# Moving the transposes of the two hidden halves within each expert tile

## What was changed

In each tile after the first, the four transposes of the first hidden half are put ahead of the last three products of the second half upwards. The second half's transposes are put behind the first eight products of the way down. The orders of ScalarE and VectorE are changed along with it; the work itself is the same.

```diff
@@ -1234,13 +1234,14 @@
 
                 if s is not None:
                     act.wait_ge(down_ready, j)
-                round_w(range(0, 3))
+                round_w(range(0, 2))
                 relu(j, 0)
+                round_w(range(2, 3))
+                round_hT(j, 0)
+                relu(j, 1)
+                round_xT(j + 1)
                 round_w(range(3, 4))
-                relu(j, 1)
-                round_hT(j, 0)
                 round_hT(j, 1)
-                round_xT(j + 1)
                 round_w(range(4, weights.CHUNKS))
 
             groups(act, group)
@@ -1488,9 +1489,9 @@
 
                 split_w(weights.DVE_CHUNKS[0:2])
                 split_hT(j, 0)
+                split_xT(j + 1)
                 split_w(weights.DVE_CHUNKS[2:3])
                 split_hT(j, 1)
-                split_xT(j + 1)
                 next_ids(j + 2, entry(dve, COLUMN + 2 + j, 0, E * NT))
                 next_gate_ids(j + 1, entry(dve, COLUMN + 1 + j, 0, E * NT))
                 split_w(weights.DVE_CHUNKS[3:])
@@ -1501,8 +1502,8 @@
                 split_w = lambda chunks: [weights.subtract(dve, V, 1, weights.size, c) for c in chunks]
                 split_w(weights.DVE_CHUNKS[0:1])
                 split_hT(1, 0)
+                split_xT(2)
                 split_hT(1, 1)
-                split_xT(2)
                 columns()
                 next_ids(3, entry(dve, COLUMN + 3, 0, E * NT))
                 next_gate_ids(2, col + 2)
@@ -1676,12 +1677,16 @@
                     weights.wait_split(pe, s)
                 pe.wait_ge(xT_split, j + 1)
                 up(off, 0, range(DC)).then_inc(up_ready, 1)
-                up(off, 1, range(DC)).then_inc(up_ready, 1)
+                up(off, 1, range(DC - 1))
                 transpose_h(j, 0)
+                up(off, 1, range(DC - 1, DC)).then_inc(up_ready, 1)
                 transpose_rows(j + 1)
+                pe.wait_ge(o_ready, j)
+                pe.wait_ge(hT_high, HALVES * j + 1)
+                down(o_ps, off, 0, ((hT_h, 0), (hT_h, 1)))
                 transpose_h(j, 1)
-                pe.wait_ge(o_ready, j)
-                down_half(o_ps, j, off, 0)
+                pe.wait_ge(hT_split, HALVES * j + 1)
+                down(o_ps, off, 0, ((hT_l, 0),))
                 down_half(o_ps, j, off, 1).then_inc(down_ready, 1)
 
             groups(pe, group)
```

## The program it belongs to

```python
h = x @ w_in
g = np.where(h > 0.0, h, np.exp(np.minimum(h, 0.0)) - 1.0)
x = g @ w_out                                    # (2304, 512), w_in (512, 2048)
...
expert_idx = np.argmax(logits, axis=1)           # 8 experts
for e in range(E):
    mask = expert_idx == e
    h = np.maximum(x[mask] @ w1[e], 0.0)         # w1[e] (512, 1024)
    out[mask] = gate_w[mask, None] * (h @ w2[e]) # w2[e] (1024, 512)
```

## Baseline

| | before |
|---|---|
| median of the timed runs | 1290.4 us |
| the profiled execution | 1287.68 us |
| its span in the trace | 1286.0 us |
| mean granted TensorE clock | 0.991 |
| TensorE matmul (PE) busy | 1224.3 us, 95% |
| TensorE weight load (PEld) busy | 1074.1 us, 84% |
| VectorE (DVE) busy | 882.8 us, 69% |
| ScalarE (ACT) busy | 691.7 us, 54% |
| GpSimd (POOL) busy | 420.2 us, 33% |

### Profiler output for the unedited kernel

One profiled execution on the slowest core, in us unless ns is written; L12 is line 12 of the kernel. 1 busy time (PEld: TensorE's weight loads), 2 busy tenths in 40 slices (PEclk: granted clock), 3 DMA queues, 4 the chain that ended last, 5 costly groups with the idle time before them and its releaser, 6 DMA issues.

```text
span 1286.0 us, 23737 instructions
## 1 busy us (share of the span) xinstructions
PE 1224.3 (95%) x7221; PEld 1074.1 (84%) x7222; DVE 882.8 (69%) x1876; ACT 691.7 (54%) x1358; POOL 420.2 (33%) x325
## 2 busy tenths in 40 slices
PE   5999999999999999989999999999989999999994
PEld 4888888888888898878898998989878778888883
DVE  6888888888888888875465656575777735242265
ACT  5788888888888888764322222222333524242353
POOL 2443344444434441003222222222224324242244
PEclk9999999999999999999999999999989999999997
DMA  6223332222233332045210101010134235151140
GB/s 192 64 85 96 95 94 85 76 76 85 84 94 90 88 94 58 20 145 186 90 43 1 49 0 49 0 49 0 58 132 156 75 131 168 41 175 33 48 154 26
DMA packets 62641, 105.60 MB, mean 82 GB/s; under 512 B 5408, under 2 KB 31152, under 8 KB 62594
## 3 DMA queue, kind: packets, MB, share of 16 engines
q1 hardware_dynamic: 58370, 94.25, 23.4%
q0 software_dynamic: 4224, 10.76, 2.5%
HBM read 79.46 MB, written 15.84 MB: 74 GB/s over the span
## 4 chain that ended last, share of the span: by engine, by line
PE 47%; DVE 5%; DMA 1%; issue 1%; POOL 1%; DVEq 0%; ACT 0%; SPq 0%; POOLq 0%; ACTq 0%
PE y_ps L1577 14%; PE hid L1562 13%; PE hid L1633 9%; PE y_ps L1639 8%; DVE we_parts L886 1%; PE y_ps L1627 1%; DVE dot_out L1277 1%; PE hid L1608 1%; DVE ex L1353 1%; PE log_ps L1639 0%; DMA rs_dram<-inv_rows 0%; POOL g_l L1113 0%; DVE g_f L1358 0%; DMA we_raw<-in_moe_w_dram 0%; DMA inv_bc<-rs_dram 0%
## 5 line engine op out<-in xcount | busy, mean ns | idle before, releaser
L487 DVE TENSOR_TENSOR pT_l<-tp,pT_h 128x512 fp32r<-128x512 f32 (+1 forms) x432 | 229.5, 553 | 58.2 <-ACT pT_h L400 53.1
L400 ACT ACTIVATE pT_h<-tp 128x512 fp32r<-128x512 f32 (+1 forms) x432 | 204.8, 495 | 89.4 <-PE tp L619 85.0
L619 PE MATMUL tp<-ident,prob 128*128 128x128 f32 x1296 | 207.9, 280 | 4.5 <-DVE pT_l L487 1.6
L1113 POOL TENSOR_TENSOR g_l<-g_f,g_h 128x384 fp32r<-128x384 f32 x96 | 104.6, 1090 | 317.0 <-ACT g_h L1168 316.9
L1577 PE MATMUL y_ps<-wo,g_h 128*128 128x512 f32 x576 | 181.9, 397 | 8.9 <-POOL g_l L1113 8.1
L1199 ACT ACTIVATE ex<-hid 128x384 f32<-128x384 f32 x96 | 47.2, 492 | 262.3 <-PE hid L1562 262.3
L582 PE MATMUL sc<-kT,qT 128*128 128x512 f32 (+1 forms) x480 | 178.1, 373 | 10.5 <-ACT prob L438 9.5
L1562 PE MATMUL hid<-x_h,wi 128*128 128x384 f32 x672 | 186.9, 339 | 0.0
L493 DVE TENSOR_REDUCE own_max<-sc 128x1 f32<-128x1024 f32 x144 | 175.2, 1216 | 10.7 <-PE sc L582 10.7
L438 ACT ACTIVATE prob<-sc,neg_max 128x1152 f32<-128x1152 f32 x144 | 176.1, 1223 | 4.3 <-DVE negated L528 4.3
L605 PE MATMUL out_ps<-pT_h,v_hl 128*128 128x256 f32 (+1 forms) x576 | 170.4, 313 | 1.2 <-DVE x_raw L503 1.1
(11 more groups left out here) (247 smaller groups left out, 2149.0 us busy)
## 6 DMA issues: line engine op xcount, KB each, us to landing
we_raw<-in_moe_w_dram SPq DMA_DIRECT2D x48, 512.0 KB, 4.9
qTs<-qT SPq DMA_DIRECT2D x32, 320.0 KB, 3.9
stage_k<-in_k_dram SPq DMA_DIRECT2D x16, 576.0 KB, 4.3
stage_q<-in_q_dram SPq DMA_DIRECT2D x16, 576.0 KB, 5.7
v_raw<-in_v_dram SPq DMA_DIRECT2D x16, 576.0 KB, 6.6
y_dram<-y_sb SPq DMA_DIRECT2D x7, 768.0 KB, 3.5
inv_bc<-rs_dram SPq DMA_DIRECT2D x32, 144.0 KB, 3.0
xT_dram<-x_out SPq DMA_DIRECT2D x16, 288.0 KB, 2.2
```

The source lines that it names most:

```text
L400: nc.scalar.activation(pT_h[:, j:j + n, at:at + P], bank(odd, r)[:, 0:n * P].rearrange("p (j n) -> p j n", n=P), ACT.Copy).then_inc(high_d ...
L487: nc.vector.tensor_tensor(pT_l[:, j:j + n, at:at + P], bank(odd, r)[:, 0:n * P].rearrange("p (j n) -> p j n", n=P), pT_h[:, j:j + n, at:at ...
L619: last = nc.tensor.transpose(bank(buf, r)[:, n * P:(n + 1) * P], prob[buf][:, j * P:(j + 1) * P], ident[:, :])
L1113: nc.gpsimd.tensor_tensor(g_l[:, b, :], g_f[:, b, :], g_h[:, b, :], ALU.subtract).then_inc(g_split, 1)
```

## Expected

TensorE was taken to set the pace in the expert tiles, so only holes could be gained: 20 tiles x 0.07 = 1.4 us, little expected from weight-splitting tiles. Forecast 1289.0 us, range 1285.0 to 1293.0, 0.97 for within 2%.

## Timing with the edit

The edit hardly moved the run time (+0.39%).

The changed kernel took 1293.61 us (median of 7 runs) against 1290.4 us: a ratio of 1.0039 with a 95% interval of 1.0027 to 1.0052. It is slower by about 5 us by that ratio (0.0039 x 1290) and by 3.2 us between the two medians, a small loss but clear of the noise. The ratios here are over fast runs alone, and of the seven runs behind the 1290.4 us one took 4489.86 us. Within 2% it counts as no change; against its own interval it is a loss.

A forecast was written before the change was run, and what follows sets the result against it.

The forecast's parts named there:

- the tiles that split weights: Tiles also splitting the next expert's weights: ScalarE's last four roundings come some 1.7 us later, VectorE later anyway, little loss expected.
- The way to a slower end: Last two tiles: weight splits end 1.7 us later in both, 3.4 us with nothing gained elsewhere, 1293.8 us.
- a hole ahead of the way down: TensorE, tile of a loaded expert: 0.13 us behind the first half's rounding, removed; net gain 0.05 to 0.1 us a tile.
- The new tight place at the second half's rounding: Rounding ends 0.88 us after its transposes' loads, four products cover 0.85 us; part of the hole comes back.
- the switches: On TensorE, the change adds two more switches between products and transposes; no separate size given.

## Afterwards

### Why the prediction was wrong

The time came out at 1293.61 us, 0.6 us above the range of 1285 to 1293 us, and on the other side: a gain of 1.4 us was forecast, a loss of 3.2 us (between the medians) to 5 us (by the ratio of the runs) was measured. The main cause: the second half's transposes, put behind eight products, end so late that what waits for them in order on ScalarE and VectorE is late too, and at a few places TensorE or the output waits for just that. With these transposes behind four products instead of eight and nothing else altered, the kernel took 1286.05 us, a ratio of 0.9984 (0.9973 to 0.9995) to the kernel before, where the change as made has 1.0039; and from tile 1 on it took 273.66 us, where the change as made took 279.32 us and the kernel before 274.98 us.

**The step that failed** is the one on the tiles that split weights: ScalarE's last four roundings come some 1.7 us later, "but VectorE was itself the later of the two by more than that, so I expect little". The delay was sized about right: counted from the first weight load of the last tile but one, these roundings begin after 9.69 us (1253.02 - 1243.33) instead of 8.31 us (1249.14 - 1240.83), 1.4 us later. What did not hold is that VectorE had room. The rounding that the first of its three last splits needs is the second of the four, and in the old order it ended only 0.93 us ahead of that split (1251.15 against 1252.08). And VectorE's own time is not a given: in its order the split of the second half and the copies of the next row ids stand ahead of the three, so it is held by the same late half. In the changed kernel:

```profile
1253.16 0.69 DVE L1419 TENSOR_TENSOR hT_l<-y_ps,hT_h 128x512 fp32r<-128x512 f32 x1
1254.16 0.15 DVE L1425 COPY in_ids<-row_of 128x1 int32 x1 [0.30 <-issue]
1255.15 0.15 DVE L1430 COPY gate_ids<-gate_of 128x1 int32 x1 [0.84 <-issue]
```

The second half's rounding ends at 1253.13, and with two pauses VectorE's three splits begin 2.29 us behind it, at 1255.42 (2.29 or 2.30 us in all three traces with this order in the last two tiles). In the kernel before that rounding ended at 1248.77, and 2.29 us from there is 1251.06, ahead of the 1252.08 at which VectorE got to them anyway. (The program reads a table entry into a register ahead of each copy; that this fills the pauses is not shown.) So the splits begin 0.84 us later in the tile, and there they meet GpSimd's split in another way. In the kernel before, that one was:

```profile
1254.15 2.48 POOL L886 TENSOR_TENSOR we_parts<-we_raw,we_parts 128x1024 f32 x1
```

By then VectorE had its first two splits all but done (the second ended at 1254.42), and only the third ran against GpSimd's. Now the first of the three runs against it, takes 4.12 us where an undisturbed one takes 1.21 us, and two whole splits still come behind: 6.39 us instead of 5.64 us. With GpSimd's split left out of the last two tiles the three took 3.50 us. Later start and longer run make 0.84 + 0.75 = 1.59 us in the tile. The last tile does the same. So TensorE waited 1.77 us longer ahead of the last tile, and the end came 1.82 us later behind it. With the old order put back in the last two tiles alone they took 45.27 us together, as before (45.17 us), not 48.57 us; the wait was 4.3 us and the ratio 1.0015. The way to a slower end that the prediction named, 3.4 us out of these two tiles, was the right one and the right size (1.58 + 1.82 us); its 1293.8 us lies outside the stated range. That the whole came out so close to 1293.8 us is luck: it had nothing gained or lost elsewhere, and both happened.

**Two costs were not in the sum at all.** Tile 1's late second half holds VectorE ahead of its table work, so the row ids for a later gather come late, 13.45 us after tile 1's first weight load before the change (1011.02) and 14.67 us after it with the change (1012.58):

```profile
1024.47 0.15 DVE L1424 COPY in_ids<-row_of 128x1 int32 x1 [0.84 <-DVE table L1481]
```

```profile
1027.25 0.15 DVE L1425 COPY in_ids<-row_of 128x1 int32 x1 [0.84 <-DVE table L1482]
```

TensorE waited 1.97 us for the rows in tile 2 where it had waited 0.52 us; with the old order in tile 1 alone it was 0.2 us. And at the entry into the second loop TensorE stood for 1.33 us (1.9 us with two later passes of that loop) where it had not stood at all; the three tiles ahead took 2.44 us longer. In the changed kernel:

```profile
1062.08 0.60 ACT L1227 ACTIVATE hT_h<-y_ps 128x512 fp32r<-128x512 f32 x1 [1.65 <-PE y_ps L1628]
...
1067.10 0.33 PEld L1634 LDWEIGHTS hid<-we_parts,xT_h 128*128 128x128 f32 x2 [1.76 <-issue]
```

There the delay is passed on one to one: the first weight load behind the entry came 4.42 us after the end of the second half's rounding in the changed kernel (1062.68 to 1067.10), 4.42 us with the transposes behind four products (1058.49 to 1062.91), and 4.42 us with the old order in the tiles that split weights (1063.77 to 1068.19). In the kernel before, that rounding ended at 1058.30, and 4.42 us from there is 1062.72, just ahead of the load at 1063.01 that the running products allowed: the entry was hidden with 0.3 us to spare. What fills these 4.42 us is open. The program reads four table entries into registers there, two at each later pass (a hold too, but a shorter one) and one at the entry into the third loop (no hold). The Trainium skill, page "Runtime: NRT & Kernel Launch", section "Instruction fetch mechanics", says that a taken branch out of the fetched window stalls an engine until the code has come; whether that is what fills these 4.42 us, no run here shows.

**The gain was there, and larger than forecast.** A plain tile went from 12.65 to 12.48 us, 0.17 us where 0.05 to 0.1 us was forecast, and the 14 tiles that lose nothing gave back 2.9 us. The mechanism was the one told, a hole ahead of the way down that goes; its size was not. Taken one by one from the trace, weight loads follow each other at 0.23 us among products and at 0.11 us among transposes. A switch moves one interval from the one to the other, 0.23 us ahead of the second load of a group of transposes and 0.11 us ahead of the second load of the products behind it, so switches cancel and only holes are left. The hole ahead of the way down was 0.27 us from load to load where 0.11 us is usual, so 0.16 us. The new one, ahead of the second half's products, is 0.38 us where 0.23 us is usual, but the next load follows after 0.11 us, not 0.23 us, so 0.03 us of it comes back. The prediction took the hole for 0.13 us less a few hundredths and let more of it come back.

**The rest of the account stood.** The new tight place at the second half's rounding is there (0.19 us of idle weight loading), and the switches cost nothing that can be seen. The two halves of the change need each other: with the first half's part alone the second half's transposes waited 0.25 us for their ReLU in each of 20 tiles, and the kernel took 1.0055 of the time before. Four products in front of them cover that wait; eight cover no more and delay all that follows.

### What to carry to other kernels

Where an operation is put off until it just suits the bottleneck engine, look at what stands behind its consumer in every other engine's order: here a plain tile gained 0.17 us, and 14 of the 20 tiles together 2.9 us, while the six tiles in which something waits for the late half took 7.2 us longer. Put it off by no more than the wait that is to be covered (0.25 us here, for which four products do and eight are too many; fewer than four were not tried). An engine with little slack at the start of such a place, at a loop's entry or in the last tile, shows up only in the timeline of that place, not in that of the steady tile. And measure a tile from a mark that the change does not move: its first weight load on TensorE, not its first ReLU, which in the tiles that split weights stood behind two roundings instead of three.

### What the runs showed of the hardware

VectorE's split of 128x1024 elements from two SBUF operands took 1.21 us alone, and 1.91 to 4.19 us where it had to wait for GpSimd's split of some 2.4 us; it then ended 1.08 or 1.09 us behind GpSimd's end every time in the eight traces, so the two do not share, one waits. It goes the other way too: where VectorE's split was under way first and kept its 1.23 us (1248.28 to 1249.51), GpSimd's took 2.79 us, and it ended 2.20 to 2.27 us behind VectorE's every time that it met one so. The Trainium skill, page "SBUF — State Buffer", section "SBUF: two separate sides", says just this: the port pair of the two engines is an exclusive lock, taken for a whole instruction by whoever starts first. The trace agrees on the lock; on who is first it can't be used, since by the profile VectorE's split started at 1255.42, 0.65 us ahead of GpSimd's, and still ended behind it, while with a lead of 0.70 us (1248.28 against 1248.98) it did not wait, and starts on GpSimd are rough.

An engine's run ahead of its own work has a size that can be read. On TensorE, from the end of the second half's rounding to the first weight load past the entry into the second loop, it is 4.42 or 4.43 us in all six kernels that show a hold there, or 3.70 us from the end of VectorE's split of that half, the last thing that TensorE's order waits for (1063.40 in the changed kernel). On VectorE it is 2.29 or 2.30 us from that rounding to the last three splits, in the three kernels with the changed order in the last two tiles. It costs nothing as long as the work already handed over lasts longer.
